# An attention loop with two if/else per pass: one place per unit parity for the attention result, a copy that keeps each block, router work behind the values

**Profiler page.** The page is one execution under the profiler, slowest core; times in us unless marked ns, Lnnn a source line. Parts: engine busy times, 40 slices in busy tenths (PEclk is TensorE's granted clock), DMA queues, the critical chain, the costliest instruction groups (busy, mean ns, idle before and its releaser), DMA issues.

```text
span 490.8 us, 12208 instructions
## 1 busy us (share of the span) xinstructions
PE 433.7 (88%) x5093; PEld 322.1 (66%) x5093; DVE 260.6 (53%) x499; ACT 188.1 (38%) x350; POOL 2.8 (1%) x14
## 2 busy tenths in 40 slices
PE   2667879878689885999979999999999999999997
PEld 2555656655333231888858888888888888888885
DVE  2446757768422006988484446444644554465443
ACT  2324434434301124755434444444444444444441
POOL 2000000000000000000000000000000000000000
PEclk9979988989859998899999999999999999999999
DMA  8549999999999997000020002000200010011002
GB/s 301 196 153 351 377 389 366 367 388 383 431 395 386 435 397 333 1 1 1 1 86 1 0 0 85 0 0 0 85 0 0 15 71 0 0 42 45 2 0 85
DMA packets 13508, 75.71 MB, mean 154 GB/s; under 512 B 2224, under 2 KB 2224, under 8 KB 9392
## 3 DMA queue, kind: packets, MB, share of 16 engines
q1 hardware_dynamic: 13488, 75.44, 38.7%
HBM read 69.14 MB, written 6.29 MB: 154 GB/s over the span
## 4 chain that ended last, share of the span: by engine, by line
PE 82%; DMA 8%; issue 5%; ACT 2%; DVE 2%; SPq 1%; DVEq 0%; ACTq 0%
PE bank L915 18%; PE bank L916 18%; PE bank L917 18%; PE bank L906 5%; DMA qkT<-in_qk 4%; PE bank L674 4%; PE bank L845 3%; DMA ring<-in_w_in 3%; PE bank L691 3%; PE bank L683 3%; PE bank L705 3%; PE bank L735 2%; PE bank L714 2%; PE bank L869 1%; PE bank L855 1%
## 5 line engine op out<-in xcount | busy, mean ns | idle before, releaser
L915 PE MATMUL bank<-wo_hi,g_hi 128*128 128x512 f32 x384 | 151.7, 395 | 3.3 <-DVE y_out L629 2.5
L916 PE MATMUL bank<-wo_lo,g_hi 128*128 128x512 f32 x384 | 151.5, 395 | 0.0
L917 PE MATMUL bank<-wo_hi,g_lo 128*128 128x512 f32 x384 | 150.3, 391 | 0.0
L613 DVE TENSOR_TENSOR sqr<-relu 128x512 f32<-128x512 f32 x96 | 66.4, 692 | 106.3 <-ACT relu L393 106.2
L393 ACT ACTIVATE relu<-bank 128x512 f32<-128x512 f32 x96 | 57.4, 598 | 157.5 <-PE bank L906 153.7
L915 PEld LDWEIGHTS bank<-wo_hi,g_hi 128*128 128x128 f32 x384 | 72.6, 189 | 21.2 <-DVE y_out L629 3.2
L917 PEld LDWEIGHTS bank<-wo_hi,g_lo 128*128 128x128 f32 x384 | 72.8, 189 | 16.1
L916 PEld LDWEIGHTS bank<-wo_lo,g_hi 128*128 128x128 f32 x384 | 72.7, 189 | 15.8
L617 DVE TENSOR_TENSOR g_lo<-sqr,g_hi 128x512 fp32r<-128x512 f32 x96 | 66.4, 692 | 3.9
L396 ACT ACTIVATE g_hi<-relu 128x512 fp32r<-128x512 f32 x96 | 60.8, 634 | 3.1
L906 PE MATMUL bank<-comb,wh 128*128 (+1 forms) x96 | 39.0, 408 | 2.9 <-DVE wh L596 2.5
(11 more groups left out here) (102 smaller groups left out, 284.5 us busy)
## 6 DMA issues: line engine op xcount, KB each, us to landing
ring<-in_w SPq DMA_DIRECT2D x16, 1024.0 KB, 10.7
qkT<-in_qk SPq DMA_DIRECT2D x16, 876.0 KB, 8.1
v_win<-in_v SPq DMA_DIRECT2D x16, 780.0 KB, 6.5
ring<-in_w SPq DMA_DIRECT2D x5, 2048.0 KB, 13.9
w_first<-in_w SPq DMA_DIRECT2D x3, 2048.0 KB, 22.0
out<-y_out SPq DMA_DIRECT2D x24, 256.0 KB, 2.1
ring<-in_w_out SPq DMA_DIRECT2D x4, 1024.0 KB, 17.2
ring<-in_w_in SPq DMA_DIRECT2D x4, 1024.0 KB, 12.7
```

What stands on the lines that cost most here:

```text
L613: nc.vector.tensor_tensor(sqr[:, f % 2], relu[:, f % 2], relu[:, f % 2], ALU.mult).then_inc(sqr_ready, 1)
L915: nc.tensor.matmul(bank[t][:], g_hi[:, f % 4, cols], wo_hi[:, f], start=(f == 0), stop=False)
L916: nc.tensor.matmul(bank[t][:], g_hi[:, f % 4, cols], wo_lo[:, f], start=False, stop=False)
L917: last = nc.tensor.matmul(bank[t][:], g_lo[:, f % 4, cols], wo_hi[:, f], start=False, stop=(f == KF - 1))
```

**Old kernel.**

| what | value |
|---|---|
| time, median of 3 runs | 492.5 us (490.77 to 493.33) |
| profiled execution, its own time | 492.55 us |
| its span | 490.8 us |
| PE busy | 433.7 us (88%) |
| DVE busy | 260.6 us (53%) |
| ACT busy | 188.1 us (38%) |
| chain that ended last | PE 82%, DMA 8%, issue 5%, ACT 2%, DVE 2% |
| one DMA landing, q/k of a unit | 876.0 KB, 8.1 us |

**Reference program.**

```python
# attention: batch 4, heads 8, seq 768, head_dim 64, 8 memory rows; a "unit" is one batch row and two heads (16 units)
for c in range(S // 32):                       # chunk of 32 queries, 16 keys left, 8 right, 8 memory keys
    k_full = concat(mem_k, k[window]); v_full = concat(mem_v, v[window])
    a = softmax(q_c @ k_full.T / sqrt(D))
    out[:, :, chunk] = a @ v_full
x = out.transpose(0, 2, 1, 3).reshape(3072, 512)
# soft mixture of experts: 8 experts, 4 slots each
logits = x @ phi                               # 3072 x 32
d = softmax over the tokens; slot_input = d.T @ x
slot_out[e] = relu(slot_input[e] @ w1[e]) @ w2[e]
y = (softmax over the slots of logits) @ slot_out
# last layer
g = s * relu(y @ w_in) ** 2 + b
return g @ w_out                               # 3072 x 512
```

**Patch.** x keeps six places, but the attention result of unit n is now always written to place 4 + n % 2 (`own`), so that the transposes of both halves of a pass need no choice. A new ScalarE copy (`keep`) moves each finished block of 128 x 768 to place n % 4 (`kept`), from which the slot sums read. The first pass makes one dummy transposition of a zeroed place. The router's token and combine transposes move from ahead of the values to behind them, and each half pass ends in one if/else on the parity of the pass. PE waits for the kept copies ahead of the slot sums, and VectorE waits, before it overwrites a place, for that place's transposes and its copy.

```diff
--- before.py
+++ after.py
@@ -153,10 +153,13 @@
 
         return v_win[a * WIN:(a + 1) * WIN, n % NV, c * VC:(c + 1) * VC]
 
-    def block_of(n):
-
-        b, u = n // HP, n % HP
-        return 2 * (b % 2) + u if u < 2 else 2 + u
+    def own(n):
+
+        return x[:, HP + n % 2]
+
+    def kept(u):
+
+        return x[:, u]
 
     ctx = ExitStack()
     with ctx:
@@ -173,6 +176,7 @@
         shifted, probs_ready = sem("shifted"), sem("probs_ready")
         probT_made, probT_ready = sem("probT_made"), sem("probT_ready")
         attn_made, osum_ready, x_ready = sem("attn_made"), sem("osum_ready"), sem("x_ready")
+        x_kept = sem("x_kept")
         xt_made, xt_ready = sem("xt_made"), sem("xt_ready")
         stats_set = sem("stats_set")
         logit_made, logit_taken, own_ready, stat_ready = (sem(n) for n in ("logit_made", "logit_taken", "own_ready", "stat_ready"))
@@ -313,9 +317,17 @@
 
             def xT_copy(n, h):
 
-                act.wait_ge(xt_made, 2 * n + h + 1)
+                act.wait_ge(xt_made, 2 * n + h + 3)
                 nc.scalar.activation(xT[:, h * HALF * P:(h + 1) * HALF * P], bank[TB[h]][:, 0:HALF * P], ACT.Copy
                                      ).then_inc(xt_ready, 1)
+
+            def keep(n):
+
+                b, u = n // HP, n % HP
+                act.wait_ge(x_ready, 2 * n + 4)
+                if u == 0 and b > 0:
+                    act.wait_ge(slot_made, b)
+                nc.scalar.activation(kept(u), own(n), ACT.Copy).then_inc(x_kept, 1)
 
             def router_read(b):
 
@@ -346,6 +358,8 @@
                 if n < UNITS:
                     probT_copy(n, 0)
                     probT_copy(n, 1)
+                if u == 2:
+                    keep(n - 2)
                 if u == 1 and b >= 0:
                     router_read(b)
                 if n + 1 < UNITS:
@@ -355,6 +369,8 @@
                     xT_copy(n - 1, 1)
                 if n + 1 < UNITS:
                     exps(n + 1, 1)
+                if n >= 1 and u != 1:
+                    keep(n - 1)
                 if u == 1 and b >= 0:
                     router_rowexp(b)
                 if u == 2 and b >= 0:
@@ -429,12 +445,16 @@
 
                 ov = bank[OB[a]][:, 0:NT * VC].rearrange("p (t c) -> p t c", c=VC)
                 dve.wait_ge(attn_made, 2 * n + 2)
+                if a == 0 and n >= 1:
+                    dve.wait_ge(xt_made, 2 * n)
+                if a == 0 and n >= 2:
+                    dve.wait_ge(x_kept, n - 1)
                 nc.vector.tensor_scalar(osum[:, a].unsqueeze(2), ov[:, :, D:VC], EPS, None, ALU.add
                                         ).then_inc(osum_ready, 1)
                 dve.wait_ge(osum_ready, 4 * n + 2 * a + 1)
                 nc.vector.reciprocal(orec[:, a], osum[:, a]).then_inc(osum_ready, 1)
                 dve.wait_ge(osum_ready, 4 * n + 2 * a + 2)
-                nc.vector.tensor_tensor(x[:, block_of(n), :, a * D:(a + 1) * D], ov[:, :, 0:D],
+                nc.vector.tensor_tensor(own(n)[:, :, a * D:(a + 1) * D], ov[:, :, 0:D],
                                         orec[:, a].unsqueeze(2).to_broadcast([P, NT, D]), ALU.mult
                                         ).then_inc(x_ready, 1)
 
@@ -502,6 +522,7 @@
             nc.vector.memset(neg_max[:], -LOWEST).then_inc(stats_set, 1)
             nc.vector.memset(den[:], 0.0).then_inc(stats_set, 1)
             nc.vector.memset(slot_sum[:], 0.0).then_inc(stats_set, 1)
+            nc.vector.memset(own(1), 0.0).then_inc(x_ready, 2)
             nc.vector.memset(osum[:, 1], 0.0).then_inc(xt_ready, 4)
             nc.vector.memset(orec[:, 0], 0.0).then_inc(logit_taken, 3)
             nc.vector.memset(orec[:, 1], 0.0).then_inc(comb_lo, 2)
@@ -693,16 +714,16 @@
                                                 win(u, a, c), start=True, stop=True)
                 last.then_inc(attn_made, 1)
 
-            def x_transposes(n, at, next_values):
-
-                pe.wait_ge(x_ready, 2 * n + 2)
+            def x_transposes(n, k, next_values):
+
+                pe.wait_ge(x_ready, 2 * n + 4)
                 for h in range(2):
                     if next_values is not None:
                         pe.wait_ge(probT_ready, 2 * n + (h + 3))
                     if next_values is not None and h == 1:
                         pe.wait_ge(*next_values)
                     for t in range(HALF):
-                        last = nc.tensor.transpose(bank[TB[h]][:, t * P:(t + 1) * P], x[:, at, HALF * h + t], ident[:])
+                        last = nc.tensor.transpose(bank[TB[h]][:, t * P:(t + 1) * P], own(k)[:, HALF * h + t], ident[:])
                     last.then_inc(xt_made, 1)
 
             def router_logits(n, b, u):
@@ -726,10 +747,11 @@
                                                    part[0:ROWS, j * P:(j + 1) * P], ident[0:ROWS, 0:ROWS])
                 last.then_inc(tok_made, 1)
 
-            def router_slots(b, even):
+            def router_slots(b):
 
                 pe.wait_ge(tok_ready, 4 * b + 4)
-                for first, half in ((even, 0), (4, 1)):
+                pe.wait_ge(x_kept, HP * b + HP)
+                for first, half in ((0, 0), (2, 1)):
                     for j in range(2):
                         for g in range(GROUPS):
                             last = nc.tensor.matmul(bank[RB][g * SLOTS:(g + 1) * SLOTS, half * 2 * P:(half + 1) * 2 * P],
@@ -761,26 +783,15 @@
                 pe.wait_ge(qk_loaded[1], 16 * m + 16)
                 prob_transposes(n, 1)
                 scores(1)
-                with pe.If(m == 0):
-                    pe.wait_ge(probT_ready, 2)
-                    pe.wait_ge(v_loaded[0], 16)
-                loaded = (v_loaded[0], 16 * m + 16)
-                with pe.If(m > 0):
-                    with pe.If(m % 2 == 0):
-                        x_transposes(n - 1, 5, loaded)
-                with pe.If(m % 4 == 1):
-                    x_transposes(n - 1, 1, loaded)
-                with pe.If(m % 4 == 3):
-                    x_transposes(n - 1, 3, loaded)
-                with pe.If(m > 1):
-                    with pe.If(m % 2 == 1):
-                        router_combine(b - 1, 0)
+                x_transposes(n - 1, 1, (v_loaded[0], 16 * m + 16))
                 values(0, 0)
                 values(0, 1)
-                with pe.If(m > 0):
-                    with pe.If(m % 2 == 0):
+                with pe.If(m % 2 == 0):
+                    with pe.If(m > 0):
                         router_logits(n - 1, b - 1, 3)
-                with pe.If(m % 2 == 1):
+                with pe.Else():
+                    with pe.If(m > 1):
+                        router_combine(b - 1, 0)
                     router_logits(n - 1, b, 1)
 
                 n = 2 * m + 1
@@ -790,30 +801,20 @@
                 prob_transposes(n, 1)
                 with pe.If(m < UNITS // 2 - 1):
                     scores(0)
-                loaded = (v_loaded[1], 16 * m + 16)
-                with pe.If(m % 4 == 0):
-                    x_transposes(n - 1, 0, loaded)
-                with pe.If(m % 4 == 2):
-                    x_transposes(n - 1, 2, loaded)
-                with pe.If(m % 2 == 1):
-                    x_transposes(n - 1, 4, loaded)
-                with pe.If(m > 1):
-                    with pe.If(m % 2 == 1):
-                        router_combine(b - 1, 1)
-                    with pe.If(m % 2 == 0):
-                        router_tokens(b - 1)
+                x_transposes(n - 1, 0, (v_loaded[1], 16 * m + 16))
                 values(1, 0)
                 values(1, 1)
                 with pe.If(m % 2 == 0):
+                    with pe.If(m > 0):
+                        router_tokens(b - 1)
                     router_logits(n - 1, b, 0)
-                with pe.If(m % 2 == 1):
+                    with pe.If(m > 0):
+                        router_slots(b - 1)
+                with pe.Else():
+                    with pe.If(m > 1):
+                        router_combine(b - 1, 1)
                     router_logits(n - 1, b, 2)
-                with pe.If(m % 4 == 2):
-                    router_slots(b - 1, 0)
-                with pe.If(m > 1):
-                    with pe.If(m % 4 == 0):
-                        router_slots(b - 1, 2)
-            x_transposes(UNITS - 1, 5, None)
+            x_transposes(UNITS - 1, 1, None)
             router_logits(UNITS - 1, B - 1, HP - 1)
 
             pe.wait_ge(stat_ready, B)
@@ -824,7 +825,7 @@
             pe.wait_ge(merge_ready, 2)
             nc.tensor.transpose(bank[SB[0]][0:1, P:P + ROWS], den[0:ROWS], ident[0:ROWS, 0:ROWS]
                                 ).then_inc(stat_made, 1)
-            router_slots(B - 1, 2 * ((B - 1) % 2))
+            router_slots(B - 1)
             pe.wait_ge(merge_ready, 7)
             nc.tensor.transpose(bank[SB[1]][0:ROWS, 0:1], mrow[:, 7], ident[0:1, 0:1]).then_inc(wcol_made, 1)
             pe.wait_ge(slotn_ready, 1)
```

**After the run.** New time over old: 0.9926, so faster.

| what | before | after |
|---|---|---|
| time, median of 20 runs | 492.43 us (486.58 to 494.51) | 488.35 us (484.44 to 492.15) |
| ratio after / before, 95% interval | | 0.9926 [0.9904, 0.9947] |
| profiled execution, its own time / span | 492.55 / 490.8 us | 487.18 / 485.3 us |
| chain: PE, DMA, issue, ACT, DVE | 82, 8, 5, 2, 2% | 79, 6, 3, 4, 7% |
| ACT busy | 188.1 us | 199.6 us |

The account below looks back on a forecast made before the run. PE was taken to bound the attention loop until about 42 us, the load queue afterwards. Terms 3.5 + 1 - 0.5 - 1 = 3 us less, from 492.5 to 489.5 us, range 486.0 to 494.0 us.

Parts of the forecast that it names:

- Less idle time in the first pass: PE before 42 us: one unconditional transposition and fewer branches remove about 3.5 us of issue bubbles, moving the whole load train.
- the two waits that were named: PE's early issue waits, where skipped branches lie: 2.23 us before the second unit's values, 1.88 us before the third's transposes.
- What is saved after 42 us turns into waits for transfers: Loop after 42 us: load queue bounds, so removed PE bubbles mostly become q/k or weight waits; only about 1 us won.
- The end of the loop: Combine transposes behind the last values put ACT's 0.39 us and DVE's 0.56 us before the last normalisation, some 1 us later.
- ScalarE has room for the keeping copy: On ACT, the keeping copy costs about as much as the two xT copies, 0.88 us a unit, and ACT has room.
- the way to the slower side: Combine units: x normalisation waits some 1 us each over six units, early bubbles stay; about 495.5 us; chance of slower 0.19.
- The dummy transposes of the first pass: First pass of the loop: the added dummy transposes cost about 0.5 us net.

**Why the prediction was right in size and wrong in place.**

The change made the kernel 0.7% faster (492.43 to 488.35 us, ratio 0.9926 [0.9904, 0.9947]). The main cause is the branches taken out of TensorE's loop: with those alone put back, and everything else of the change kept, the kernel took 495.14 us, 1.0044 [0.9996, 1.0092] of the time before. The forecast was 489.5 us. Its sum came out partly by luck, because two of its terms were both too small and of opposite sign: what is gained after 42 us and what the end of the loop costs.

**Less idle time in the first pass, 3.5 us: held, though not at the place named.** PE's issue waits between 13 and 42 us are 8.4 to 11.2 us in the five traces with separate Ifs behind the values and 4.2 to 4.9 us in the three with one if/else. The queue that loads instructions moved five blocks up to 42 us in each of the five traces and four in each of the three. The fifth unit's scores start at 37.05, 40.47 and 39.98 us in the traces of before and of its copy with lighter transfers, and at 36.75 and 34.53 us in those of after and its copy, 3.5 us earlier on average; the profiled pair alone shows 0.3 us, since its trace of before was a quick one and after waited 1.2 us for q/k. Of the two waits that were named, the 1.88 us at the turn of the loop went. The 2.23 us ahead of the second unit's values stayed as 2.39 us, in the middle of an unbroken run of products, and was 4.48 us, again inside such a run, with the token and combine transposes put back ahead of the values; no branch stands there.

The Trainium skill (Runtime: NRT & Kernel Launch, Instruction fetch mechanics) says that instructions are streamed in blocks of 16 KiB and that a taken branch whose target is outside the window stops execution until that page is fetched. The trace agrees on the block: the instruction queue moved 0.21 MB in 13 packets, 16 KB each. One of these packets falls inside the wait of 2.39 us (24.2 us) and one inside that of 4.48 us (22.5 us). That the waits of the first pass are such fetches was not tried by itself. The idle time ahead of the x transposes in the later passes is no such fetch: this queue moved no packet between 42 and 123 us in any of the eight traces.

**"What is saved after 42 us turns into waits for transfers", 1 us: this step failed.** The forecast took the transfers as full from 42 us on, by a stretch from 160 us on that was. Between 42 and 115 us the DMA share was 0.96, and the rate 376 GB/s, against 413 GB/s between 160 and 175 us of the same trace. Removing the branches shortened the eight units between the eighth and the sixteenth scores from 58.8 us (57.3 us in a second trace of before) to 54.1 us, and the rate rose to 411 GB/s. With the branches alone put back it was 57.3 us and 371 GB/s again, at full clock. What goes on there is a loop between two engines: SyncE may load the values of the unit after next only when PE has finished this one's, and it holds back the q/k and weights behind them. In the four long half passes of the kernel before, 8.3 to 9.1 us from one values load to the next, the queue ran dry; PE then waited for q/k (2.7 us in all) and worked on at a lower clock behind two of these waits. After the change the loads of the same stretch lie 5.8 to 7.6 us apart. With three quarters of each w1 block left out of the transfers the change was worth only 2.0 us in the same eight units instead of 4.7 us (3.2 us against the second trace of before), so PE's own idle time is part of the gain there and its effect on the load queue another. How they divide rests on single traces.

**The branches, priced.** In the first half of a pass PE stood idle ahead of the x transposes for 1.16 us where five conditions are tested on the way to the body, for 0.95 us where four are and for 0.58 us where three are (at full clock). So by this estimate a further condition costs 0.2 to 0.4 us, the jump over its body included. The Trainium skill (Advanced Engine Details and Errata, Control Flow Timing) gives about 108 ns for a compare-and-branch. The trace has more for each condition; the program also computes each condition from the pass number, and no run prices that by itself.

**The end of the loop, -1 us: right in sign, three times too small.** From the sixteenth scores to the first product of the experts the kernel took 24.5 to 24.8 us in all traces without the keeping copy and 26.7 to 27.8 us in all traces with it; from before to after it is 2.9 us. The forecast had only the combine transposes behind the last values. The 2.9 us have three parts. Up to the x transposes of the unit before the last it is 8.3 us instead of 7.5 us, in each of five traces with the keeping copy, whatever the branches and the order. That fits the copy, 0.7 us, which the forecast left out. From there to the last x transposes it is 5.9 us instead of 4.4 us: the term that was forecast, 1.5 us instead of 1 us; with the branches put back it is 5.7 us, at full clock as well. Behind them come 0.7 us more, where the clock was low (the six x transposes took 1.54 us instead of 0.88 us). With the combine transposes ahead of the values again the middle part was still 5.7 us, but at the low clock, so what their place alone costs stays open.

**"ScalarE has room for the keeping copy": this step failed too.** ACT was busy for 41% of the span, but the copy of 0.84 us stands in its program ahead of the combine copy for which VectorE's normalisation of x waits. That is 0.7 us in such a unit: VectorE waits 1.81 us for the combine copy instead of 1.08 us. PE's waits for the normalised x grew to 7.4 us between 42 and 123 us, from none that the profile lists before. The larger part of them is no new work but the chain of maxima, exponentials, combine copy and normalisation on VectorE and ScalarE, which PE's own idle time used to cover (2.65 us of wait behind the sixteenth scores, of which 0.7 us are the copy): with the branches put back and the copy kept, the waits for x were 1.1 us. So part of what the branches gave back became a new wait. The prediction named this as the way to the slower side; it happened and was covered by the larger gain. With the old branches back, copy and order together left the kernel at 1.0044 [0.9996, 1.0092], so their net price is not settled by times. With the token and combine transposes ahead of the values the kernel took 485.32 us, 0.9833 [0.9754, 0.9911], while the waits for x stayed (8.3 us).

**The dummy transposes of the first pass, 0.5 us net: not settled.** They ran for 1.5 us where PE stood idle for 1.42 us before, and a wait of 1.36 us came a little later; the third unit's scores started 0.6 us later than before. But the first wait alone was 1.42, 3.12 and 4.04 us in the three traces of the old loop, so one pair cannot show the term.

**What to carry to other kernels.**

A DMA share near 1 in a window does not mean that the transfers set the pace (0.96 went with 376 GB/s here, 1.01 with 411 GB/s): compare the GB/s of the stretch with that of a stretch that is surely full, and look for single windows that fall below. Where a compute engine's progress releases the next loads, its idle time counts twice, once itself and once as a hole in the transfers. When idle time is taken from one engine, look for the chain on the others that it covered, and when work is given to an engine that is idle half the time, check what stands right behind it in that engine's program and who waits for that.

**What the runs showed of the hardware.**

Waits for issue on PE in the first passes of a loop were 4 to 11 us in all, single ones up to 4.5 us, and lay also in the middle of straight runs of matmuls; in the middle passes of the kernel after the longest was 0.5 us. They vary by up to 2.8 us between traces of kernels with the same loop on PE (8.4, 9.3 and 11.2 us), which is not far from what the whole change is worth (3.6 us), so a pair of single traces cannot price such a change. The instruction queue with packets of 16 KB moved four or five of them up to 42 us and none between 42 and 123 us; waits for issue of up to 1.16 us behind tested conditions came in that stretch all the same. TensorE's granted clock fell in one trace of before to half, which is its level of 1.2 GHz, between 72 and 76 us, after PE had been idle for 0.63 and 1.13 us with three matmuls between; x transposes then took 1.54 us instead of 0.87 us. In the second trace PE had waits of 0.62 and 0.67 us at the same place and the clock was 0.76 there, between its two levels on average.
